# A fused convolution and two mixtures of experts on one core: last chunk, flag, taps, banks and stores rearranged

### Which function is being tuned?

```python
# 1. dynamic convolution: 8 heads of 24 channels, 7 taps, softmax over the taps
w = softmax(weight_gen, axis=-1)                         # [4, 3584, 8, 7], + 1e-9 under the fraction
x_pad = np.concatenate([zeros(4, 6, 192), x], axis=1)
out = np.einsum('bshk,bskhg->bshg', w, windows(x_pad))   # tap k reads token s + k - 6
# 2. soft mixture: 8 experts, 4 slots each, F = 1024
logits = x @ phi                                         # [N, 32]
d = exp(logits - logits.max(0)); d /= d.sum(0) + 1e-9    # softmax over the tokens
slot_input = d.T @ x                                     # [32, 192]
slot_out[e] = np.maximum(slot_input[e] @ w1[e], 0.0) @ w2[e]
x = softmax(logits, axis=1) @ slot_out
# 3. top-1 mixture: 8 experts, F = 1024
logits = x @ w_gate; e_idx = argmax(logits, axis=1)
gate_w = softmax(logits)[e_idx]; eom = sigmoid(x @ w_output_gate)
out = gate_w * eom[e_idx] * (np.maximum(x @ w1[e_idx], 0.0) @ w2[e_idx])
```

### What was edited?

- The product number k of the convolution now uses tap 6 - k. In the first chunk, the first product waits for the main part of x only, and the halo is waited for from the second on; GpSimd's weights are normalised after VectorE's, and the next chunk's maxima come after the second product.
- The last chunk has a step of its own: evacuations are shared between ScalarE and VectorE, maximum and exponential read the logits from PSUM, and the transposed slot sums come from one pair of matmuls. The denominator is applied after the soft experts' second matmul. Transposes and row jobs come in a new order.
- GpSimd's cuts of `eT` go in four parts. The first fetch of the expert's first weights is a quarter, the second three quarters.
- The slot weights of quarters 2 and 3 go to banks 6 and 7.
- The choices are compared in two halves in the last block's steps, and the flag is computed there; gate steps for a block are done one block earlier.
- In the last step of each block the row groups go in the order 2, 3, 0, 1. The last block is stored in two transfers of two rows each, and the flag is read ahead of them.

```diff
@@ sync: the end
-            for s in range(B):
-                t = (NBLK - 1) * B + s
-                if s < 2:
-                    sp.wait_ge(y_sb, t + 1)
-                else:
-                    sp.wait_ge(y_tail, s - 1)
-                sp.dma_start(out_d[:, t * D:(t + 1) * D], y_all[:, t * D:(t + 1) * D]).then_inc(out_done, 16)
-            sp.wait_ge(out_done, NOUT)
             sp.wait_ge(m_flag, 1)
             mixed = sp.value_load(e0i[0:1, 1:2], min_val=0, max_val=1)
+            for s in LAST_ORDER[::2]:
+                t = (NBLK - 1) * B + s
+                if s == LAST_ORDER[0]:
+                    sp.wait_ge(y_sb, YP)
+                else:
+                    sp.wait_ge(y_tail, 2)
+                sp.dma_start(out_d[:, t * D:(t + 2) * D], y_all[:, t * D:(t + 2) * D]).then_inc(out_done, 16)
+            sp.wait_ge(out_done, NOUT)
@@ scalar: the last chunk
+            def last_step():
+                c = C - 1
+                new, old = neg_max[:, c % 2:c % 2 + 1], neg_max[:, 1 - c % 2:2 - c % 2]
+                row_exp(0)
+                xT_evac(c, (0, 2))
+                x_evac(c, c % 2, 0)
+                act.wait_ge(nm_sb, C)
+                nc.scalar.activation(dT[:, :, :], p_logT.rearrange("p (h t) -> p h t", h=2), ACT.Exp, bias=new).then_inc(dT_sb, 1)
+                x_evac(c, c % 2, 1)
...
@@ scalar: the bridge
-            eT_evac(0)
             act.wait_ge(siT_ps, 1)
             nc.scalar.copy(s_inT[:, :, :].rearrange("p a m -> p (a m)"), p_misc[0:DH, 256:256 + 2 * M]).then_inc(siT_sb, 1)
+            eT_evac(0)
...
-            eT_evac(1)
             relu_rows(0, 0)
+            row_exp(1)
             relu_rows(0, 1)
-            row_exp(2)
             relu_rows(1, 0)
             hT_evac(0, 0)
             hT_evac(0, 1)
             relu_rows(1, 1)
+            row_exp(2)
             row_exp(3)
...
-            nc.scalar.copy(y_s[:, 0, :], bank[6][:, 0:D]).then_inc(ys_sb, 1)
+            act.wait_ge(sd_rec, 1)
+            nc.scalar.mul(y_s[:, 0, :], bank[6][:, 0:D], s_den[:, 1:2]).then_inc(ys_sb, 1)
@@ tensor: the last chunk and the bridge
+            def last_step():
+                c = C - 1
+                slot_sums(c - 1, (c - 1) % 2)
+                logits(c)
+                back(c, 0)
+                back(c, 1)
+                pe.wait_ge(nq_sb, 1)
+                nc.tensor.matmul(P_Q, repT[:, :], neg_q[:, :], start=True, stop=True).then_inc(nq_ps, 1)
+                back(c, 2)
+                pe.wait_ge(dT_sb, C)
+                for half in range(2):
+                    mm = nc.tensor.transpose(p_dT_end[:, half * P:(half + 1) * P], dT[:, half, :], ident[:, :])
+                mm.then_inc(dT_ps, 1)
+                back(c, 3)
+                pe.wait_ge(nt_sb, 1)
+                nc.tensor.matmul(P_TOP, rep[:, :], neg_top[:, :], start=True, stop=True).then_inc(nt_ps, 1)
+                pe.wait_ge(xc_end, 2)
+                slot_sums(c, c % 2)
...
-            nc.tensor.matmul(p_misc[0:M, 0:D + 1], repT_g[:, :], s_acc[:, (C - 1) % 2, :], start=True, stop=True).then_inc(sq_ps, 1)
-            pe.wait_ge(lag_sb, 1)
-            eT_turn(1)
-            pe.wait_ge(si_sb, 1)
+            total = s_acc[:, (C - 1) % 2, :]
             for a in range(2):
-                mm = nc.tensor.transpose(p_misc[0:DH, 256 + a * M:256 + (a + 1) * M], s_in[:, a * DH:(a + 1) * DH], ident[0:M, 0:M])
+                mm = nc.tensor.matmul(p_misc[0:DH, 256 + a * M:256 + (a + 1) * M], total[:, a * DH:(a + 1) * DH],
+                                      repT_g[:, 0, :], start=True, stop=True)
             mm.then_inc(siT_ps, 1)
+            nc.tensor.matmul(bank[4][:, 0:1], repT_g[:, :, :].rearrange("p q m -> p (q m)"), total[:, D:D + 1],
+                             start=True, stop=True).then_inc(dn_ps, 1)
@@ tensor: the pass
+            def choices_counted():
+                pe.wait_ge(y_even_sb, 2 * (NBLK - 1))
+                pe.wait_ge(m_sum, 2)
+                for half in range(2):
+                    mm = nc.tensor.matmul(p_same, same[:, half:half + 1], ones[:, 0:1], start=(half == 0), stop=(half == 1))
+                mm.then_inc(m_ps, 1)
...
-                for s in range(B):
-                    if first and fc == 0:
-                        pe.wait_ge(gs_lo, NG * n + s + 1)
+                for s in LAST_ORDER if fc == FC - 1 else range(B):
+                    if first and fc == 0 and s == 0:
+                        pe.wait_ge(gs_lo, NG * n + 2)
@@ vector: the convolution
                 if k == 0:
                     dve.wait_ge(x_in[par], 8 * (c - par) + 16)
-                    if isinstance(c, int) and c == 0:
-                        dve.wait_ge(halo_in, 2 * nb * 16)
                     dve.wait_ge(w_norm, c + 1)
+                elif k == 1 and isinstance(c, int) and c == 0:
+                    dve.wait_ge(halo_in, 2 * nb * 16)
...
-            row_todo = a0 + a1 + b0 + b1 + a2 + a3 + b2 + b3
+            row_todo = a0 + b0 + a1 + b1 + a2 + a3 + b2 + b3
...
                 if drain(c):
-                    rows(6)
+                    rows(2)
+                    xT_end(1)
@@ vector: the pass
-                        for _ in range(1 if fc < 3 else 2):
+                        if last and isinstance(n, int):
+                            if 3 <= fc < 5:
+                                chosen(fc - 3)
+                            if 5 <= fc < 7:
+                                same_choice(fc - 5)
+                            if fc == FC - 1:
+                                mixed_flag()
+                        for _ in range(((0, 0, 2, 2, 2, 2, 3, 2) if first else (2, 2, 2, 1, 0, 2, 2, 2))[fc]):
                             if todo:
                                 todo.pop(0)()
                     assert not todo
-                    if last and isinstance(n, int):
-                        chosen()
                     if last:
+                        y_scale(b, par, n, 3)
                         y_scale(b, par, n, 1)
-                        y_scale(b, par, n, 3)
-                        y_tail_sum(n, 2)
-                        y_tail_sum(n, 3)
-                    if last and isinstance(n, int):
-                        same_choice()
+                        y_tail_sum(n, 0)
+                        y_tail_sum(n, 1)
```

More of the change, by code:

```diff
@@ L56, in wait_for @@
     eng.wait_ge(sem, count)
+CUT = 4
+LAST_ORDER = (2, 3, 0, 1)
 def mixed_experts(nc, x, weight_gen, phi, s_w1, s_w2, w_gate, w_ogate, h_w1, h_w2, out):
@@ L65, in mixed_experts @@
     PB = seq // T
-    NOUT = (NBLK - 1 + B) * 16
+    NOUT = (NBLK - 1 + B // 2) * 16
     NQ = 4
@@ L200, in mixed_experts @@
         p_cmx = bank[3][:, BK - 1:BK]
-        P_Q, P_TOP = bank[5][0:M, 0:B], bank[5][:, B:B + 1]
-        p_gs = bank[0:NG]
+        P_Q, P_TOP = bank[0][0:M, 0:B], bank[0][:, B:B + 1]
+        p_dT_end = bank[1][:, 0:2 * P]
+        p_gs = [bank[k] for k in (0, 1, 6, 7)]
         p_h = [bank[4], bank[5]]
@@ L230, in mixed_experts @@
             sem(n) for n in ("part_set", "nq_sb", "nq_ps", "nt_sb", "nt_ps", "lag_sb", "lag_ex", "rg_sb"))
-        sq_ps, sd_add, sd_rec, si_sb, siT_ps, siT_sb, up_ps, up_sb, hT_ps, hT_sb, ys_ps, ys_sb, so_ps, so_sb = (
-            sem(n) for n in ("sq_ps", "sd_add", "sd_rec", "si_sb", "siT_ps", "siT_sb", "up_ps", "up_sb", "hT_ps", "hT_sb",
+        xc_end, dn_ps, sd_add, sd_rec, siT_ps, siT_sb, up_ps, up_sb, hT_ps, hT_sb, ys_ps, ys_sb, so_ps, so_sb = (
+            sem(n) for n in ("xc_end", "dn_ps", "sd_add", "sd_rec", "siT_ps", "siT_sb", "up_ps", "up_sb", "hT_ps", "hT_sb",
                              "ys_ps", "ys_sb", "so_ps", "so_sb"))
@@ L495, in cut @@
                     pool.wait_ge(h_ps, n * NBLK * FC)
[L496 to L503, removed]
+                for i in range(CUT):
+                    at = slice(i * BQ // CUT, (i + 1) * BQ // CUT)
+                    v = eT[:, q * BQ:(q + 1) * BQ, :][:, at, :]
+                    if isinstance(n, int):
+                        nc.gpsimd.tensor_copy(eT_hi[:, at, :], v).then_inc(eT_cut_hi, 1)
+                    else:
+                        nc.gpsimd.tensor_tensor(eT_hi[:, at, :], v, ones[:, 0:1].unsqueeze(2).broadcast_to([P, at.stop - at.start, P]),
+                                                ALU.mult).then_inc(eT_cut_hi, 1)
+                    pool.wait_ge(eT_cut_hi, CUT * k + i + 1)
+                    nc.gpsimd.tensor_tensor(eT_lo[:, at, :], v, eT_hi[:, at, :].bitcast(F32), ALU.subtract).then_inc(eT_cut_lo, 1)
             def w2_cut(n):
@@ L511, in w2_cut, with y_sum @@
                                             ALU.subtract).then_inc(w2_lo[k], 1)
-            def y_sum(b, n, s, last):
+            def y_sum(b, n, s):
                 blk = n * NBLK + b
-                first_two = s < 2 if last else s >= 2
+                first_two = s in LAST_ORDER[:2]
                 pool.wait_ge(y_odd_sb if s % 2 else y_even_sb, 2 * blk + (1 if first_two else 2))
@@ L522, in y_sum @@
```

(133 more changed lines are left out.)

53 lines of the change are left out of this document (23 added, 30 removed).

### What does the profiler show before the change?

One profiled execution on the slowest core, in us unless ns is written; L12 is line 12 of the kernel. 1 busy time (PEld: TensorE's weight loads), 2 busy tenths in 40 slices (PEclk: granted clock), 3 DMA queues, 4 the chain that ended last, 5 costly groups with the idle time before them and its releaser, 6 DMA issues.

```text
span 531.3 us, 12449 instructions
## 1 busy us (share of the span) xinstructions
PE 512.5 (96%) x4060; PEld 473.0 (89%) x4060; DVE 404.2 (76%) x825; ACT 281.6 (53%) x615; POOL 217.5 (41%) x191
## 2 busy tenths in 40 slices
PE   5899999999999999999999999999999999999993
PEld 4799998899999658899999999999999999999993
DVE  5999999999999565667666777666776667676774
ACT  2144444434444543566556665566655665556651
POOL 5998888888783200431112511123311231112210
PEclk9999999999999999999999999999999999999997
DMA  8455667776320795331000430000520001000011
GB/s 262 171 192 182 193 221 232 218 208 191 121 105 1 230 241 147 73 97 60 31 30 30 118 109 30 30 30 31 140 89 30 30 30 60 30 30 30 31 59 35
DMA packets 36393, 55.46 MB, mean 104 GB/s; under 512 B 3212, under 2 KB 29068, under 8 KB 34696
## 3 DMA queue, kind: packets, MB, share of 16 engines
q1 hardware_dynamic: 36240, 54.76, 33.6%
q10 hardware_dynamic: 120, 0.28, 0.2%
HBM read 36.68 MB, written 11.01 MB: 90 GB/s over the span
## 4 chain that ended last, share of the span: by engine, by line
PE 90%; DVE 3%; ACT 2%; DMA 2%; issue 1%; ACTq 0%; SPq 0%; POOL 0%; DVEq 0%; POOLq 0%
PE bank L985 32%; PE bank L759 19%; PE bank L987 15%; PE bank L965 11%; PE bank L790 3%; PE bank L801 3%; ACT xcT L590 2%; PE bank L827 1%; PE bank L901 1%; DVE prod L1109 1%; DMA x_raw<-in_x 1%; PE bank L922 1%; DMA w2e<-in_moe_w 1%; PE bank L877 1%; PE bank L815 1%
## 5 line engine op out<-in xcount | busy, mean ns | idle before, releaser
L985 PE MATMUL bank<-w2s,h_hi 128*128 128x384 f32 x896 | 268.3, 355 | 0.5 <-DVE gs L1375 0.5
L987 PE MATMUL bank<-w2s,h_lo 128*128 128x192 f32 x896 | 224.3, 250 | 0.0
L1392 DVE SCALAR_TENSOR_TENSOR h_lo<-bank,h_hi 128x512 fp32r<-128x512 f32 x224 | 154.9, 691 | 82.9 <-PE bank L987 43.6
L710 ACT ACTIVATE h_hi<-bank 128x512 fp32r<-128x512 f32 x224 | 134.6, 601 | 113.2 <-PE bank L965 112.8
L987 PEld LDWEIGHTS bank<-w2s,h_lo 128*128 128x128 f32 x896 | 170.4, 190 | 9.5
L985 PEld LDWEIGHTS bank<-w2s,h_hi 128*128 128x128 f32 x896 | 168.9, 188 | 1.9 <-DVE gs L1375 0.7
L521 POOL TENSOR_TENSOR y_all<-y_even 128x192 f32<-128x192 f32 x55 | 33.0, 600 | 234.9 <-ACT y_even L704 234.9
L759 PE MATMUL bank<-ident,prod 128*128 128x128 f32 x1020 | 119.5, 274 | 3.3 <-DVE prod L1109 3.2
L1109 DVE TENSOR_TENSOR prod<-x_raw,bank 128x1536 f32<-128x1536 f32 x70 | 119.8, 1744 | 1.3 <-DMA x_raw<-in_x 1.2
L759 PEld LDWEIGHTS bank<-ident,prod 128*128 128x128 f32 x1020 | 111.9, 140 | 10.0 <-issue 6.2
L965 PE MATMUL bank<-cT,gs 128*128 (+1 forms) x224 | 93.2, 417 | 0.1
(11 more groups left out here) (133 smaller groups left out, 376.3 us busy)
## 6 DMA issues: line engine op xcount, KB each, us to landing
x_raw<-in_x SPq DMA_DIRECT2D x13, 1344.0 KB, 6.0
out<-y_all SPq DMA_DIRECT2D x27, 384.0 KB, 2.4
sw<-in_moe_w SPq DMA_DIRECT2D x8, 768.0 KB, 8.6
cT<-eT_hi SPq DMA_DIRECT2D x32, 112.0 KB, 2.3
cT<-eT_lo SPq DMA_DIRECT2D x32, 112.0 KB, 2.3
w_raw<-in_weight_gen SPq DMA_DIRECT2D x14, 224.0 KB, 8.2
sw2b<-in_moe_w SPq DMA_DIRECT2D x1, 3072.0 KB, 19.8
sw2a<-in_moe_w SPq DMA_DIRECT2D x2, 768.0 KB, 8.3
```

What stands on the lines that cost most here:

```text
L710: nc.scalar.activation(h_hi[:, fc % 4, :], p_h[fc % 2][:, :], ACT.Relu).then_inc(hi_sb, 1)
L985: nc.tensor.matmul(y_bank(par, s)[:, 0:2 * D], h_hi[:, fc % 4, s * P:(s + 1) * P], w2s[:, fc, :], start=(fc == 0), stop=False)
L987: mm = nc.tensor.matmul(y_bank(par, s)[:, D:2 * D], h_lo[:, fc % 4, s * P:(s + 1) * P], w2s[:, fc, 0:D], start=False, stop=(fc == FC - 1))
L1392: nc.vector.scalar_tensor_tensor(h_lo[:, fc % 4, :], p_h[fc % 2][:, :], 0.0, h_hi[:, fc % 4, :].bitcast(F32), ALU.max, ALU.subtract).then_ ...
```

### How fast was the old version?

| what | us |
|---|---|
| median of three executions | 532.43 |
| the profiled execution's own time | 533.1 |
| its span in the profile | 531.3 |
| TensorE (matmul) busy | 512.5 (96%) |
| VectorE busy | 404.2 (76%) |
| ScalarE busy | 281.6 (53%) |
| GpSimd busy | 217.5 (41%) |

### Faster or slower?

Run time went down by 1.3%.

The changed kernel took 525.79 us, the median of four runs (525.57 to 527.5), beside 532.42 us for the kernel before: a ratio of 0.9871, 95% interval 0.9853 to 0.989, or 6.6 us less. The time lies 0.01 us under the predicted range, and 2.2 us under the predicted 528.0 us. The profiled execution took 525.92 us, with a span of 524.1 us; that of before took 533.1 us with 531.3 us. The two profiled executions thus differ by 7.2 us, the medians by 6.6.

What follows compares the result with a forecast made beforehand. TensorE was taken as the limit in the two long stretches, so only edges counted: 1.1 + 1.6 + 0.9 + 1.0 - 0.2 = 4.4 us off 532.4, so 528.0 us, range 525.8 to 530.3.

Steps and rivals of the forecast that it cites:

- the end: Behind the last row sums: comparison's reduction and flag move into the last block, flag read before the last store lands; about 1.0 us.
- The start: First convolution product, which waited 1.19 us for the halo transfers: with taps reversed it starts about 1.1 us earlier.
- the bridge: From slot sums' matmul to first expert matmul, 2.21 us: transposed sums directly about 0.9, shared evacuations perhaps 0.3; taken as 1.6 us.
- The first block of the pass: Fourth row group, held until 215.10 by slot weights in shared banks: other banks save about 0.9 us.
- TensorE is the limit in the long stretches, so I count only the edges: Convolution chunks and the last pass's 224 hidden groups: almost no gaps, matmuls unchanged, so no gain was counted there.
- Counting in the block: Last block of the pass: two small matmuls placed inside it cost 0.2 us.
- The rival, row jobs that run into the bridge: After the convolution: some 3.4 us of VectorE work delays exponentials and gates, eating the rest; 532.5 us, chance 0.14 within 0.5%.

### Why was the prediction wrong in size?

The direction was right: 4.4 us were forecast off 532.4, and 6.6 us came. Between the two profiled executions the difference is 7.2 us, and their stretches tell where it lies. The main causes are two: the pace of the last pass, 2.57 us, which I had not counted at all, and the end, 2.68 us, which I had counted at 1.0. The start and the bridge gave 2.67 us, as forecast. The first block of the pass, which was to give 0.9 us, gave none; the misses partly offset each other, and had that gain come too, the forecast would have been further off.

**The step that failed: "TensorE is the limit in the long stretches, so I count only the edges".** The pass makes the last layer in 28 blocks of eight steps, and in the kernel before it lost 0.095 us a block on the mean (eight steps of 1.3791 us instead of 1.3672). At the start of a block TensorE writes again into the PSUM bank of row group 3, which ScalarE has to scale first. In one such block ScalarE had finished at 325.46 us; TensorE's weight load, due at 325.41, and its matmul stood at 325.52, and the step took 1.471 us in place of 1.367. The new order of the row groups in a block's last step finishes groups 2 and 3 about 0.57 us earlier (two groups of 0.285 us each). ScalarE then scales them 0.35 us earlier, counted from the matmul beside them that makes the next step's activations (the hidden matmul), and the matmul comes 0.38 us after the scaling. The mean step of the pass fell from 1.379 to 1.367 us, which is 2.57 us over the 216 steps compared. With the old order put back in all blocks but the last, the step went to 1.383 us and the span from 524.1 to 526.7 us; with the new order alone in the kernel before, the step fell to 1.367 us and the time to 0.9952 of the kernel before (0.9926 to 0.9978). So the order is shown to be the cause, and the earlier gate steps are not. TensorE's busy share of 96% over the kernel hid this, since the profile shows no idle time at the stall: it shows in a weight load that starts 0.10 us late, a matmul of 0.44 us in place of 0.36, and the distance between matmuls of one kind.

**The end: right mechanism, wrong size.** The flag tells all engines whether further passes are needed. I took 1.0 us for moving the comparison and the flag ahead of the last sums, which is close to the reduction's 1.07 us. The stretch from the last row matmul to the end fell from 8.63 to 5.95 us, 2.7 us; in the other kernels with an early flag it took 5.21 to 6.25 us. I had left out what follows the flag: each engine's branch past the passes that are not needed, and its drain. In the kernel before TensorE's branch took 4.49 us, and TensorE was the last engine to drain, at 530.99 of 531.28 us. With an early flag the same branch, 4.45 us, runs beside the last sums and stores. Putting the flag back behind the last sums, with the larger stores kept, took this stretch to 8.42 us, with GpSimd's drain the last and TensorE's 0.46 us ahead of it. The Trainium skill, in "Runtime: NRT & Kernel Launch", section "Instruction fetch mechanics", says that a taken branch to a target outside the present window waits for a fetch of instructions. The trace agrees in that instruction transfers of 16 KB start at 518.41 and 519.59 us, within TensorE's branch from 518.08 to 522.53; it does not say for which engine they are. Part of the gain was given back: the last store's issue took 1.78 us where it took 0.45 us at most in the kernels with a late flag, and it landed 3.7 us after its issue, where with the flag late it landed after 2.0. What lengthens the issue stays open; instruction transfers run at that time, but this was not isolated. The engine that waits for this landing, at 523.34 us, is now the last to drain. Four smaller stores in place of two had the same long issue (1.56 us) and the same span (524.2 us), so the larger stores are not the cause.

**The first block: the term did not come.** I took 0.9 us for the slot weights in other banks, because the fourth row group of the first step was held up. The time from the chosen expert to the seventh hidden matmul went from 15.89 to 16.05 us. In the kernel before the fourth group started 0.95 us after the third, where 0.28 is the usual distance, so that some 0.67 us were to be had. The fetch of the expert's first weights in a quarter and three quarters, which I had not priced, took about as much back: with two halves again, and the new banks kept, the stretch took 15.29 us, 0.76 less than in the changed kernel and 0.60 less than in the kernel before. With the quarter kept and the old banks put back it took 16.34 us, with a wait of 0.24 us for row group 4, so beside the new fetch the banks give 0.3 us, hardly more than the 0.2 to 0.3 us by which like kernels differ in this stretch.

**Counting in the block.** The two small matmuls that count the agreeing choices for the flag were put at 0.2 us; from the 223rd hidden matmul to the last row matmul the changed kernel takes 5.52 us, the kernel before 5.17, and with the counting put back behind the pass it is 5.17 us again: 0.35 us.

**The start and the bridge held.** The first products no longer wait for the halo: 1.15 us at the end of the convolution, 1.1 forecast. The pair of matmuls that gives the transposed sums, with the last chunk's new step, brought 1.51 us, 1.6 forecast. No run put either back alone. The bridge's stretch is 9.55 to 9.56 us in two kernels without its change and 8.05 us in six with it; the end of the convolution differs by 0.3 us between the two kernels without the change, so the start's 1.15 us is less firm.

**The rival, row jobs that run into the bridge, was real and small.** TensorE waits 0.56 us for a copy that ScalarE makes behind the last exponentials, and these behind VectorE's row jobs; the bridge from the first expert matmul to the chosen expert is 0.23 us longer, not 4 us.

### What carries over to other kernels?

A loop on an engine that is "always busy" is to be measured by the distance between two of its instructions of one kind: one step of 1.39 or 1.47 us in eight, among steps of 1.37, was a stall here, though no idle time is shown, and it was mended by finishing first what must be freed first. The chain of waits may end before the span does. The rest, here 5.7 us, belongs to somebody, and branches on late data can be the owner, so the data of a last decision should be made as early as other engines have room. A transfer that was split so that its first part came early held up its second part, on which the rest waited; two halves did better here by 0.76 us.

### What did the runs show of the hardware?

The same kind of compare-and-branch took 3.5 to 4.9 us on TensorE in eight traces, and 0.05 to 0.06 us on ScalarE, GpSimd, VectorE and the store queue's engine; the drain that follows came about 0.5 us after the branch on VectorE and on the store queue's engine, but 2.7 to 4.4 us after it on ScalarE and GpSimd. The Trainium skill, in "Advanced Engine Details and Errata", section "Control Flow Timing", gives about 108 ns for a compare-and-branch; no engine here shows that, and the measured times decide. One issue of the last stores took 1.0 to 1.8 us in all five kernels whose branches on the other engines came before it or beside it, with stores of one row or of two, where issues took 0.36 to 0.45 us in the three others.

A matmul whose weight load had to wait 0.10 us for its bank was recorded as 0.44 us in place of 0.36, and the wait not as idle time.
